# Attention loads and expert prefetches in 256 KB pieces, four in flight, with the expert units spread over the attention steps

**Profiler page.** One profiled execution on the slowest core, in us unless ns is written; L12 is line 12 of the kernel. 1 busy time (PEld: TensorE's weight loads), 2 busy tenths in 40 slices (PEclk: granted clock), 3 DMA queues, 4 the chain that ended last, 5 costly groups with the idle time before them and its releaser, 6 DMA issues.

```text
span 399.2 us, 10380 instructions
## 1 busy us (share of the span) xinstructions
PE 362.4 (91%) x4324; PEld 205.5 (51%) x4324; DVE 225.5 (56%) x405; ACT 170.2 (43%) x266; POOL 71.0 (18%) x80
## 2 busy tenths in 40 slices
PE   5795997997988979995996999999999999999997
PEld 2784787886866644441332334444444444444444
DVE  2696698896985862654497545444444444444410
ACT  1363363453543520114446345544444554455521
POOL 2000000000000000000001334433333333333310
PEclk9899898998996999997899899999999999999999
DMA  7987787896997999999930010211111111111122
GB/s 295 332 312 284 270 281 298 297 315 238 335 343 291 421 418 386 376 422 420 401 150 1 2 53 28 80 55 53 53 55 53 53 53 53 53 53 53 53 79 79
DMA packets 20808, 78.25 MB, mean 196 GB/s; under 512 B 2720, under 2 KB 2976, under 8 KB 16672
## 3 DMA queue, kind: packets, MB, share of 16 engines
q1 hardware_dynamic: 20768, 77.67, 51.1%
HBM read 68.22 MB, written 9.44 MB: 195 GB/s over the span
## 4 chain that ended last, share of the span: by engine, by line
PE 77%; DMA 8%; DVE 5%; issue 5%; ACT 3%; POOL 1%; SPq 0%; DVEq 0%; ACTq 0%
PE bank L629 32%; PE pair_s L388 7%; PE pair_x L412 6%; PE pair_x L421 5%; DMA ring<-experts 5%; PE pair_t L399 4%; DMA arena<-kT 3%; PE bank L429 3%; PE pair_s L612 3%; PE pair_t L612 3%; PE pair_x L612 2%; DVE w_max L896 2%; PE bank L445 2%; PE pair_x L535 2%; PE pair_x L563 2%
## 5 line engine op out<-in xcount | busy, mean ns | idle before, releaser
L629 PE MATMUL bank<-ring 128*128 128x512 f16 x630 | 145.8, 381 | 3.9 <-POOL ring L1152 3.8
L629 PEld LDWEIGHTS bank<-ring 128*128 128x128 f16 x630 | 61.4, 98 | 80.3 <-issue 7.3
L1152 POOL TENSOR_TENSOR ring<-ring 128x512 f16<-128x512 f32 x54 | 62.4, 1157 | 109.6 <-ACT ring L1065 109.6
L1065 ACT CAST ring<-ring 128x512 f16<-128x512 f32 x54 | 33.3, 618 | 55.2 <-DVE ring L932 55.2
L924 DVE SCALAR_TENSOR_TENSOR ring<-pair_s,ring 128x512 f32<-128x512 f32 x27 | 18.7, 691 | 42.7 <-ACT ring L1059 42.7
L924 DVE SCALAR_TENSOR_TENSOR ring<-pair_x,ring 128x512 f32<-128x512 f32 x27 | 18.7, 692 | 40.6 <-ACT ring L1059 40.4
L412 PE MATMUL pair_x<-arena 64*64 64x64 f32 x1152 | 29.6, 227 | 8.2 <-issue 7.2
L388 PE MATMUL pair_s<-arena 64*64 64x64 f32 x1152 | 30.7, 235 | 5.2 <-DVE arena L718 2.8
L388 PEld LDWEIGHTS pair_s<-arena 64*64 64x64 f32 x1152 | 28.2, 143 | 6.8 <-issue 4.7
L412 PEld LDWEIGHTS pair_x<-arena 64*64 64x64 f32 x1152 | 26.7, 137 | 5.7 <-issue 5.7
L1136 POOL PARTITION_ALL_REDUCE newmax<-gmax x9 | 3.9, 437 | 140.3 <-DVE gmax L734 140.3
(11 more groups left out here) (135 smaller groups left out, 439.6 us busy)
## 6 DMA issues: line engine op xcount, KB each, us to landing
ring<-experts SPq DMA_DIRECT2D x29, 1024.0 KB, 9.9
arena<-qT SPq DMA_DIRECT2D x18, 512.0 KB, 5.5
arena<-kT SPq DMA_DIRECT2D x18, 512.0 KB, 6.2
arena<-v SPq DMA_DIRECT2D x18, 512.0 KB, 4.9
out<-ring SPq DMA_DIRECT2D x35, 256.0 KB, 2.0
arena<-w SPq DMA_DIRECT2D x12, 384.0 KB, 17.9
arena<-experts SPq DMA_DIRECT2D x3, 1024.0 KB, 16.7
work<-wout SPq DMA_DIRECT2D x1, 1024.0 KB, 14.5
```

What stands on the lines that cost most here:

```text
L629: mm = pe.matmul(bank[6 + m % 2][:, :], left, right, start=(r == 0), stop=(r == 3 * FB - 1))
L1065: act.copy(h_hi[par][:, f, :], h32[f % 2]).then_inc(hi_done, 1)
L1152: pool.tensor_tensor(h_lo[par][:, f, :], h32[f % 2], h_hi[par][:, f, :], ALU.subtract)\
```

**Timings so far.**

| | us |
|---|---|
| median of 3 runs | 397.67 (397.45 to 399.56) |
| profiled execution, its own time | 401.02 |
| span of that profile | 399.2 |
| first score matmul of attention (chain of waits) | 6.58 |
| last value matmuls of attention begin (chain of waits) | 140.24 |
| first expert matmul (chain of waits) | 153.66 |
| expert chain waits for a `ring` transfer (chain of waits) | 166.78 to 186.56 |
| maxima of the last block's weights, after their landing (chain of waits) | 200.97 |

**Task.**

```python
# q, k, v: 8 x 8 heads x 576 x 64, chunks of 64 tokens
scores = matmul(q_c, k_c.T) / 8;  attn = softmax(scores);  x = matmul(attn, v_c)     # -> 4608 x 512
logits = x @ phi                                  # 512 x 32 slots (8 experts x 4)
d = softmax over tokens(logits);  slot_input = d.T @ x
slot_out[e] = maximum(slot_input[e] @ w1[e], 0) @ w2[e]     # w1: 8 x 512 x 1024, w2: 8 x 1024 x 512
y = softmax over slots(logits) @ slot_out
h = maximum(maximum(y @ W1, y @ W2), y @ W3)      # 512 x 768 each
out = h @ w_out                                   # 768 x 512
```

**Modification.** The transfers of the attention phase are cut in pieces of 256 KB (512 words of each partition), and SyncE starts a piece only when the piece four before it has landed; this holds over q, k, v and the ring together. The v of steps 0 and 1 is issued in the loop, behind the q and k of steps 2 and 3, and not ahead of them. The 16 ring units, which were issued one at every second step from 1 to 15 and four each at steps 16 and 17, are issued in quarters: two quarters before the q and k loads and two after them at each of the steps 2 to 17. At steps 2 and later the load of v follows the step's q and k. TensorE waits for the halves of q, k and v at the first and the third of its four blocks, and for each ring unit by itself. The transfers behind attention stay as they were.

```diff
@@ -33,6 +33,9 @@
 QUANTA = TILES // 2
 QW = 4 * 4 * CHUNK
 UNIT = 2048
+PARTS = 2
+PIECE = QW // PARTS
+IN_FLIGHT = 4
 RING = 16
 WARM = 12
 AHEAD = 3
@@ -193,9 +196,8 @@
         c16 = sem("c16")
         warm_zero = sem("warm_zero")
         phi_in = sem("phi_in")
-        qk_in = [sem(f"qk_in{i}") for i in range(2)]
-        v_in = [sem(f"v_in{i}") for i in range(2)]
-        prefetched = sem("prefetched")
+        q_in, k_in, v_in = ([[sem(f"{n}_in{i}{r}") for r in range(PARTS)] for i in range(2)] for n in "qkv")
+        prefetched = [sem(f"prefetched{r}") for r in range(UNIT // PIECE)]
         unit_in = {n: sem(f"unit_in{n}") for n in range(RING, 4 * EXPERTS)}
         w_in = [sem(f"w_in{n}") for n in range(2 * FB)]
         wout_a_in = sem("wout_a_in")
@@ -305,35 +307,54 @@
             sp.dma_start(phi_sb[:, :, :], phi.rearrange("(b p) s -> p b s", p=P)).then_inc(phi_in, 16)
 
 
-            def load_qk(i):
+            flight = []
+
+            def transfer(to, what, landed, count):
+
+                if len(flight) >= IN_FLIGHT:
+                    sp.wait_ge(*flight[-IN_FLIGHT])
+                sp.dma_start(to, what).then_inc(landed, 16)
+                flight.append((landed, count))
+
+            def load(i, at, what, landed):
+                for r in range(PARTS):
+                    piece = slice(PIECE * r, PIECE * r + PIECE)
+                    transfer(arena[:, QW * at:QW * at + QW][:, piece], what[i][:, piece], landed[i % 2][r],
+                             16 * (i // 2 + 1))
+
+            def load_q(i):
                 wait(sp, s_done, i - 1)
-                sp.dma_start(q_sb[i % 2].rearrange("p c g t -> p (c g t)"), qT[i]).then_inc(qk_in[i % 2], 16)
-                sp.dma_start(k_sb[i % 2].rearrange("p c g t -> p (c g t)"), kT[i]).then_inc(qk_in[i % 2], 16)
+                load(i, 2 * (i % 2), qT, q_in)
+
+            def load_k(i):
+                wait(sp, s_done, i - 1)
+                load(i, 2 * (i % 2) + 1, kT, k_in)
 
             def load_v(i):
                 wait(sp, x_done, i - 1)
-                sp.dma_start(v_sb[i % 2].rearrange("p c g t -> p (c g t)"), v[i]).then_inc(v_in[i % 2], 16)
-
-            fetched = itertools.count()
-
-            def prefetch(count):
-                for n in itertools.islice(fetched, count):
-                    sp.dma_start(ring[:, n * UNIT:(n + 1) * UNIT], experts[n]).then_inc(prefetched, 16)
-
-            load_qk(0)
-            load_qk(1)
-            load_v(0)
-            load_v(1)
+                load(i, 4 + i % 2, v, v_in)
+
+            pieces = itertools.product(range(RING), range(UNIT // PIECE))
+
+            def prefetch(quarters):
+                for n, r in itertools.islice(pieces, quarters * UNIT // PIECE // 4):
+                    piece = slice(PIECE * r, PIECE * r + PIECE)
+                    transfer(ring[:, UNIT * n:UNIT * n + UNIT][:, piece], experts[n][:, piece], prefetched[r],
+                             16 * (n + 1))
+
+            for i in range(2):
+                load_q(i)
+                load_k(i)
 
 
             for i in range(QUANTA):
-                if i > 1:
-                    load_v(i)
+                early = 2 if i > 1 else 0
+                prefetch(early)
                 if i + 2 < QUANTA:
-                    load_qk(i + 2)
-                    prefetch(i % 2)
-                else:
-                    prefetch(4)
+                    load_q(i + 2)
+                    load_k(i + 2)
+                prefetch(early)
+                load_v(i)
 
             last_reads = [(s_done, QUANTA - 1), (s_done, QUANTA), (x_done, QUANTA)]
             for n in range(RING, EARLY):
@@ -378,9 +399,11 @@
         def _(pe):
             def scores(i, u, g):
 
-                pe.wait_ge(qk_in[u], 32 * (g + 1))
                 wait(pe, shifted, i)
                 for c in range(4):
+                    if c * PARTS % 4 == 0:
+                        pe.wait_ge(q_in[u][c * PARTS // 4], 16 * (g + 1))
+                        pe.wait_ge(k_in[u][c * PARTS // 4], 16 * (g + 1))
                     for pair in range(4):
                         at = 256 * (c // 2) + CHUNK * pair
                         for e in range(2):
@@ -401,10 +424,11 @@
 
             def values(i, u, g):
 
-                pe.wait_ge(v_in[u], 16 * (g + 1))
                 pe.wait_ge(pT_sb, i + 1)
                 wait(pe, xT_in_sb, i)
                 for c in range(4):
+                    if c * PARTS % 4 == 0:
+                        pe.wait_ge(v_in[u][c * PARTS // 4], 16 * (g + 1))
                     for pair in range(4):
                         at = 256 * (c // 2) + CHUNK * pair
                         for e in range(2):
@@ -519,7 +543,8 @@
             def arrived(e, i):
 
                 if e < 4:
-                    pe.wait_ge(prefetched, 16 * RING)
+                    for r in range(UNIT // PIECE):
+                        pe.wait_ge(prefetched[r], 16 * (4 * e + i + 1))
                 else:
                     pe.wait_ge(unit_in[4 * e + i], 16)
```

**Forecast.** Attention was taken as bound by engines, a late start and TensorE stalls, then full DMA engines; 9 us from start and stalls, cut to about 6.5 by bandwidth, gave 391.0 us, 383 to 399 in 8 of 10 cases.

**Effect.** The edit cost 9.3% of the run time.

The changed kernel takes 435.83 us against 398.62 us: a ratio of 1.0932, 95% interval 1.0848 to 1.1016. It is slower, by about 37 us.

A forecast was written before the change was run, and what follows sets the result against it.

The forecast's parts named there:

- the second part of the kernel: From the end of attention to about 201 us, then the expert chain: claimed to move with attention's end, its 19 MB staying.
- four pieces in flight do not limit: Attention phase: a 256 KB transfer landing in 2.0 us was claimed to keep four in flight from limiting.
- bandwidth caps the gain: Attention phase: 45.1 MB at 342 GB/s need 132 us, last v near 134, so 6 us gained at most.
- the queues were held to 315 GB/s: Attention phase, strongest way to slower: phase needs 143 us, values start 4 us later, about 401 us; slower given 0.16.
- TensorE's stalls of 12 us: Inside attention's matmul groups: taken for instruction fetches behind deep queues; half, 6 us, expected to go with 1 MB in flight.
- 3 of the 7.6 us at the start: Start of attention, step 2's k: v of steps 0 and 1 behind early q and k should return about 3 us.

**Why the prediction was wrong.**

The main cause is the limit of four pieces in flight. It holds the transfers of the attention phase to 262 GB/s, because a piece of 256 KB (262 thousand bytes) takes about 4 us to land with three others under way, and four pieces over 4.0 us are that rate. The 45.1 MB of the phase, q, k, v and the first 16 expert units, then need 172 us. With the limit taken away the kernel went from a ratio to the kernel before of 1.093 (435.8 us) to one of 1.026 (409.3 us); with eight in flight instead of four it took 403.2 us, at 347 GB/s. Why a piece takes 4 us at that depth is not shown.

The prediction's points, one by one:

- That the second part of the kernel only moves with the end of attention: right. From the first expert to the end it took 245.5 us before and 244.1 after, and with no limit 244.3. It held less well (248.9 us) with the limit and the units issued as before, where the last unit of the ring landed at 178.6 us, after the first expert had begun.
- That four pieces in flight do not limit, because a piece of 256 KB lands in 2.0 us: this is the step that failed. The 2.0 us were those of the output stores late in the kernel, in a stretch where the core moves 50 GB/s and the DMA engines are 0.13 busy. Loaded pieces with three others in flight landed in 3.9 to 4.2 us. With 4 us in place of 2.0 the same division gives 262 GB/s in place of 524, and decides the case.
- That bandwidth caps the gain, with 342 GB/s for full engines and the last v at 134 us: the rate was right. Without the limit the pieces moved 344 GB/s at a busy share of 0.97. But the last v landed at 141.2 us, and in 16 to 150 us TensorE waited for no landing at all, so the cap was not what held this run. Nor does a busy share show what is the bound: with four in flight it stood at 0.83 while TensorE waited 33.4 us of 134 for landings.
- That it could go slower if the queues were held to 315 GB/s: the right mechanism, at a price too small. At 262 GB/s the values of the last step began at 178 us, 38 later than before, and not 4.
- That TensorE's stalls of 12 us are instruction fetches held up behind deep queues, and that half would go: that they are fetches is shown, that deep queues hold them up fits the traces, but it could not pay. The stalls lie whole multiples of 256 TensorE instructions apart, and each ends 1.2 to 1.6 us after a 16 KB packet of the queue `instruction` has landed. From the same place one block earlier to the start of that packet it took 3.0 us in the median before, 3.5 with no limit and 1.8 with four in flight. All 12.7 us of stalls went, but in the same stretch TensorE now waited 33.4 us for v and k. With four in flight and the units issued as before 5.2 us of stalls were left, beside 15.4 us of waits for v and k. With eight in flight 16.5 us of stalls are back, with no limit 18.5. With a limit each block of instructions also lasts longer (7.8 us in the median, 5.9 before), and what the earlier fetch and the slower pace each did was not taken apart.
- That issuing v of the first steps later returns 3 of the 7.6 us at the start: it did not, and there were never 3 us to return. The 7.6 us are the way of the k transfer, most of which passes while TensorE works or waits for VectorE; TensorE stood idle for that k for 1.24 us. With no limit, where k is no longer awaited, it stands idle for VectorE in its place, and the scores of step 2 begin at 16.25 us instead of 16.20. With four in flight they began at 15.65, so 0.55 us came back, 0.41 of which stand already at the first scores (6.17 instead of 6.58).

TensorE at the scores of step 2 (start, duration, what; in brackets the idle time before them and what ended it), before and with no limit:

```profile
16.20 1.39 PE L388 MATMUL pair_s<-arena 64*64 64x64 f32 x58 [1.24 <-DMA arena<-kT]
16.25 1.39 PE L411 MATMUL pair_s<-arena 64*64 64x64 f32 x58 [1.35 <-DVE arena L743]
```

What the even spread of the expert units over the steps does: it puts 2.62 MB in each step. With the limit it costs about 2 points: 428.6 us without it, 435.8 with it. With no limit the ratios are 1.026 with it (409.3 us) and 1.011 with the units issued as before (401.4 us), but they come from different chips, and eight in flight with the spread took 403.2 us on the second of them; its cost without a limit lies between nothing and 1.5% and stays open. The spread finishes the ring early (with no limit at 138.2 us), but the later units wait for the first expert to free its buffers (the first of them landed in the ring at 166.0), so nothing is gained from that. The size of the pieces matters little: 407.5 us with 512 KB against 409.3 with 256 KB, both without a limit.

The Trainium skill, "DMA: Bandwidth & Descriptors", section "Anatomy of one DMA — SWDGE (gpsimd) path", gives a transfer about 2.0 us of fixed cost and bytes over 436 GB/s, for another way of issuing. By that a piece of 256 KB takes 2.6 us, an estimate, and four in flight would carry about 400 GB/s. The runs do not agree where transfers overlap: 3.9 to 4.2 us and 262 GB/s; the measurement decides.

**What to carry to other kernels.**

Before limiting what is in flight, divide the bytes in flight by a landing time taken from loads under load, not from a lone store; compare that rate with what the phase has to move per step. If a limit is wanted, make it large enough that the engines stay full: here 1 MB held the rate to 262 GB/s and 2 MB carried 347. Spreading transfers evenly pays only where something waits for them to be early; here, under the limit, it added traffic to the steps that were bound (435.8 us with it, 428.6 without), and what came after could not start sooner.

**What was not expected of the hardware.**

- The busy share of the DMA engines and their rate do not go together: 0.83 busy at 262 GB/s with four pieces in flight, 0.82 busy at 300 GB/s in the kernel before (16 to 130 us), 0.97 at 344 with no limit.
- With 1 MB in flight two pieces of 512 KB were slower (ratio 1.141) than four of 256 KB (1.093): the smaller pieces help a short queue, and without a limit their size hardly shows.
- TensorE stalls inside groups of matmuls, for no semaphore: 12.7 us before, 18.5 us with the DMA engines full. They lie whole multiples of 256 TensorE instructions apart and end 1.2 to 1.6 us after a 16 KB packet of the queue `instruction` has landed. With 1 MB in flight that packet starts 1.8 us (median) after the place one block earlier, with no limit 3.5 us.
